# Three stages on one core: single input buffers, two g buffers, and the logits and slot products one step earlier

## The diff under test

q, k, v get one buffer each instead of two, and g two instead of three. The normalized attention output uses the softmax scores' buffer. The space holds eight weight pieces instead of two, and all places of weight pieces form one ring of 37. On each engine the order inside a step is new: g of a tile is half transposed in its own step, the logits, their sums and the running maximum follow in the next step, and the slot products in the one after that, early. The product of w_out and phi accumulates over the blocks of the model dimension in one bank and is transposed, instead of four partial products being copied and summed. VectorE instead of ScalarE rounds the first quarter of w_in.

```diff
+        qT = sb("qT", [P, HP * P])
+        kw = sb("kw", [P, HP, C, SLOTK])
+        v_in = sb("v_in", [P, C, HP, D + 1])
...
-        early = sb("early", [P, 2048])
+        early = sb("early", [P, 8192])
         wout = sb("wout", [P, FT, DM])
-        g = sb("g", [P, 3, F])
+        g = sb("g", [P, 2, F])
...
+        xn = sc
...
+            def load_qk(n):
+                need(sp, sc_psum, n)
+                sp.dma_start(qT[:, :], qT_d[n // T, n % T]).then_inc(q_ready, 16)
+                sp.dma_start(kw[:, :, :, :], kw_d[n // T, n % T]).then_inc(k_ready, 16)
+
+            def load_v(n):
+                need(sp, o_psum, n)
+                sp.dma_start(v_in[:, :, :, :], vw_d[n // T, n % T]).then_inc(v_ready, 16)
...
+            for n in range(2, N):
+                load_qk(n)
+                load_v(n)
+                if n == 2:
+                    sp.wait_ge(w_lo_done, FC)
+                if n < 4:
+                    for c in range(4):
+                        load_quarter(n - 2, c)
+                if n == 4:
+                    sp.wait_ge(wp_psum, 1)
+                if n in (4, 5):
+                    for f in (2 * n - 8, 2 * n - 7):
                         sp.dma_start(wout[:, 4 * f:4 * f + 4, :], w_out[:, 4 * f:4 * f + 4, :]).then_inc(wout_ready, 16)
-            for b in range(1, B):
-                for t in range(T):
-                    sp.wait_ge(o_psum, b * T + (t - 1))
-                    load_qk(b, t)
-                    load_v(b, t)
-
-            for stage in range(15):
-                if stage == 0:
+
+            for i in range(EARLY, 60):
...
-                mm(l_bank(n)[:, 2 * P + NS:2 * P + 2 * NS], dT[0:NS, :], ident[0:NS, 0:NS],
-                   start=True, stop=True).then_inc(dk_psum, 1)
+                transpose(mb[:, 2 * P + NS:2 * P + 2 * NS], dT[0:NS, :]).then_inc(dk_psum, 1)
...
-            def wp_product(f):
-                pe.wait_ge(woT_ready[f], 16)
-                need(pe, wp_part, f - 1)
-                for kd in range(KD):
-                    i = mm(wp_bank[f % 2][NS * kd:NS * kd + NS, :], phi_s[:, kd, :], woT[:, f, kd, :], start=True, stop=True)
-                i.then_inc(wp_psum, 1)
-
-            def wp_sums(f):
-                pe.wait_ge(wp_part, max(f + 1, 3))
+            def wp_product(kd):
+                pe.wait_ge(woT_ready[kd], 16)
+                for f in range(FC):
+                    i = mm(sl[NS * f:NS * f + NS, :], phi_s[:, kd, :], woT[:, kd, f, :], start=kd == 0, stop=kd == KD - 1)
+                if kd == KD - 1:
+                    i.then_inc(wp_psum, 1)
+
+            def wp_turns():
+                pe.wait_ge(wp_row, 1)
                 for j in range(4):
-                    i = mm(sl[:, P * f + NS * j:P * f + NS * j + NS], wp_parts[:, f, j * P:j * P + P], srep[:, 0:NS],
-                           start=True, stop=True)
-                if f == FC - 1:
-                    i.then_inc(wps_psum, 1)
+                    i = transpose(mb[:, j * P:j * P + P], wp_rows[:, j * P:j * P + P])
+                i.then_inc(wpT_psum, 1)
...
                 if here:
                     hidden(*here, 0)
+                if prev2:
+                    d_transpose(*prev2)
                 if nxt:
                     scores(*nxt)
                 if second:
                     wp_product(2)
-                if prev2 and not last:
-                    if known and n == 2:
-                        pe.wait_ge(wp_sb, 1)
-                    logits(*prev2)
-                if prev:
-                    g_transposes(*prev, 0)
-                if here:
-                    hidden(*here, 1)
-                if second:
                     wp_product(3)
                 if prev:
-                    g_transposes(*prev, 1)
+                    g_transposes(*prev, 2)
                 if prev2:
-                    add_quadrants(*prev2)
+                    slots(*prev2)
+                if here:
+                    hidden(*here, 1)
+                if prev:
+                    g_transposes(*prev, 3)
                 if nxt:
                     p_transposes(*nxt)
                 if here:
                     hidden(*here, 2)
+                if first:
+                    wp_product(0)
+                if second:
+                    wp_turns()
                 if nxt:
                     attend(*nxt)
                 if prev:
-                    g_transposes(*prev, 2)
-                if drain:
-                    g_transposes(*prev, 3)
-                if prev2:
-                    d_transpose(*prev2)
-                if drain:
+                    if known and n == 1:
+                        pe.wait_ge(wp_sb, 1)
                     logits(*prev)
-                if second:
-                    wp_sums(0)
-                    wp_sums(1)
+                if here:
+                    g_transposes(*here, 0)
                 if here:
                     hidden(*here, 3, range(0, KD // 2))
                 if nxt:
                     x_transposes(*nxt)
-                if prev and not drain:
-                    g_transposes(*prev, 3)
-                if here:
+                if prev:
+                    add_quadrants(*prev)
+                if here:
+                    g_transposes(*here, 1)
                     hidden(*here, 3, range(KD // 2, KD))
                 if first:
-                    wp_product(0)
                     wp_product(1)
-                if second:
-                    wp_sums(2)
-                    wp_sums(3)
-                if prev2:
-                    slots(*prev2)
 
...
+            def wp_row_copy():
+                act.wait_ge(wp_psum, 1)
+                A(wp_rows, sl[:, :], ACT.Copy).then_inc(wp_row, 1)
 
...
                     inverse(FC * n - 1, 1)
                     inverse2(FC * n - 1, 1)
-                if known and n == 2:
-                    wp_copy()
                 if here:
                     hidden_reads(*here, 0)
                 if first:
                     w_high(3)
-                if prev2:
-                    part_copy(*prev2)
                 if prev:
-                    gT_copy(*prev, 0)
+                    gT_copy(*prev, 2)
                 if nxt:
                     softmax_exp(*nxt)
+                if known and n == 1:
+                    wp_row_copy()
                 if here:
                     inverse(FC * n, 0)
                     inverse2(FC * n, 0)
-                if here:
                     hidden_reads(*here, 1)
                 if prev:
-                    gT_copy(*prev, 1)
+                    gT_copy(*prev, 3)
                 if nxt:
                     pT_copy(*nxt)
-                if drain:
-                    gT_copy(*prev, 2)
-                    gT_copy(*prev, 3)
-                if prev2:
-                    dispatch_exp(*prev2)
-                if here:
-                    hidden_reads(*here, 2)
-                if prev and not drain:
-                    gT_copy(*prev, 2)
                 if here:
                     inverse(FC * n + 1, 1)
                     inverse2(FC * n + 1, 1)
+                if known and n == 1:
+                    wp_copy()
+                if here:
+                    hidden_reads(*here, 2)
+                if prev:
+                    part_copy(*prev)
+                if here:
+                    gT_copy(*here, 0)
                 if nxt:
                     x_high(*nxt)
-                if prev and not drain:
-                    gT_copy(*prev, 3)
-                if here:
-                    hidden_reads(*here, 3)
+                if here:
                     inverse(FC * n + 2, 0)
                     inverse2(FC * n + 2, 0)
+                    gT_copy(*here, 1)
+                if prev:
+                    dispatch_exp(*prev)
+                if here:
+                    hidden_reads(*here, 3)
 
...
-                    need(dve, slot_psum, b * T + t - 2)
-                V.scalar_tensor_tensor(out=g[:, t % 3, 512 * f:512 * f + 512], in0=tt[:, e, :], scalar=pc[:, 0:1],
+                    need(dve, slot_psum, b * T + t - 1)
+                V.scalar_tensor_tensor(out=g[:, t % 2, 512 * f:512 * f + 512], in0=tt[:, e, :], scalar=pc[:, 0:1],
                                        in1=qq[:, e, :], op0=ALU.add, op1=ALU.mult).then_inc(g_done, 1)
 
...
                 here, nxt, prev, prev2 = (tile(o) for o in (0, 1, -1, -2))
                 second = known and n == 1
+                if prev2:
+                    d_copy(*prev2)
                 if prev:
                     activation(*prev, 3)
-                if second:
-                    wp_copy(0)
-                    wp_copy(1)
                 if nxt:
                     softmax_max(*nxt)
                 if here:
                     cubic(*here, 0)
                 if first:
                     w_low(3)
-                if second:
-                    wp_copy(2)
+                if prev2:
+                    accumulate(*prev2)
```

(142 more changed lines are left out.)

81 lines of the change are left out of this document (25 added, 56 removed).

## The program it belongs to

```python
x = attention(q, k, v, mem_k, mem_v)         # chunks of 32, windows of 8 + 56 keys -> (3072, 512)
h = x @ w_in                                  # 512 -> 2048
g = (a0 + a1*h + a2*h*h + a3*h*h*h) / (1 + |b0|*|h| + |b1|*h*h + 1e-6)
x = g @ w_out                                 # 2048 -> 512
logits = x @ phi                              # 32 slots: 8 experts of 4
d = softmax(logits, over rows); slot_input = d.T @ x
for e in range(8):                            # w1[e] 512 x 1024, w2[e] 1024 x 512
    slot_out[e] = relu(slot_input[e] @ w1[e]) @ w2[e]
out = softmax(logits, over slots) @ slot_out
```

## Where the time went without the edit

| | us |
|---|---|
| median of 3 runs | 555.74 (553.39 to 555.97) |
| the profiled execution, its time | 553.14 |
| its span | 551.4 |
| TensorE busy | 517.7 (94%) |
| VectorE busy | 445.9 (81%) |
| ScalarE busy | 409.9 (74%) |
| TensorE clock granted, mean | 0.985 |

### Its profile

One profiled execution on the slowest core, in us unless ns is written; L12 is line 12 of the kernel. 1 busy time (PEld: TensorE's weight loads), 2 busy tenths in 40 slices (PEclk: granted clock), 3 DMA queues, 4 the chain that ended last, 5 costly groups with the idle time before them and its releaser, 6 DMA issues.

```text
span 551.4 us, 15811 instructions
## 1 busy us (share of the span) xinstructions
PE 517.7 (94%) x6560; PEld 379.6 (69%) x6560; DVE 445.9 (81%) x827; ACT 409.9 (74%) x775; POOL 0.2 (0%) x4
## 2 busy tenths in 40 slices
PE   2889999999999999999999999999999999679993
PEld 1657877777877787778777877877787777424552
DVE  2998889999998899899989999989899899551243
ACT  3776888889888888888888889888888888511122
POOL 0000000000000000000000000000000000000000
PEclk9999999999999999999999999999999999879997
DMA  8950692023203211320222032203211158998998
GB/s 348 425 237 2 216 356 100 3 97 98 77 23 97 97 56 44 99 97 23 77 99 97 3 97 97 88 12 99 97 39 61 45 188 303 413 348 343 412 411 366
DMA packets 23398, 85.29 MB, mean 155 GB/s; under 512 B 2592, under 2 KB 2720, under 8 KB 21408
## 3 DMA queue, kind: packets, MB, share of 16 engines
q1 hardware_dynamic: 23184, 84.09, 40.9%
q10 hardware_dynamic: 144, 0.20, 0.1%
HBM read 77.99 MB, written 6.29 MB: 153 GB/s over the span
## 4 chain that ended last, share of the span: by engine, by line
PE 89%; DVE 5%; issue 2%; ACT 2%; DMA 1%; SPq 0%; DVEq 0%; ACTq 0%
PE hb L404 17%; PE hb L406 16%; PE hb L405 16%; PE gb L343 9%; PE sl L452 4%; PE mb L428 4%; PE at L343 4%; PE at L381 3%; PE at L357 3%; PE mb L443 1%; PE hb L619 1%; PE at L581 1%; PE hb L581 1%; PE sl L567 1%; PE mb L436 1%
## 5 line engine op out<-in xcount | busy, mean ns | idle before, releaser
L404 PE MATMUL hb<-w_hi,x_hi 128*128 128x512 f32 x384 | 162.7, 424 | 1.8 <-DVE x_lo L886 1.8
L406 PE MATMUL hb<-w_hi,x_lo 128*128 128x512 f32 x384 | 152.0, 396 | 0.0
L405 PE MATMUL hb<-w_lo,x_hi 128*128 128x512 f32 x384 | 151.7, 395 | 0.0
L404 PEld LDWEIGHTS hb<-w_hi,x_hi 128*128 128x128 f32 x384 | 72.7, 189 | 33.5 <-issue 18.5
L406 PEld LDWEIGHTS hb<-w_hi,x_lo 128*128 128x128 f32 x384 | 72.4, 188 | 16.9
L895 DVE SCALAR_TENSOR_TENSOR qq<-h,bm,ab 128x512 f32<-128x512 f32 x96 | 71.9, 749 | 12.6 <-ACT h L700 12.6
L405 PEld LDWEIGHTS hb<-w_lo,x_hi 128*128 128x128 f32 x384 | 72.9, 190 | 12.0
L698 ACT ACTIVATE hs<-hb 128x512 f32<-128x512 f32 x96 | 56.6, 589 | 29.4 <-PE hb L406 29.2
L705 ACT ACTIVATE qq<-qq,cq 128x512 f32<-128x512 f32 x96 | 69.8, 728 | 10.5 <-DVE qq L895 10.3
L900 DVE SCALAR_TENSOR_TENSOR tt<-tt,cst,hs 128x512 f32<-128x512 f32 x96 | 72.2, 752 | 3.4
L910 DVE SCALAR_TENSOR_TENSOR g<-tt,cst,qq 128x512 f32<-128x512 f32 x96 | 71.6, 748 | 2.0
(11 more groups left out here) (154 smaller groups left out, 551.5 us busy)
## 6 DMA issues: line engine op xcount, KB each, us to landing
place<-w SPq DMA_DIRECT2D x60, 512.0 KB, 8.2
v_in<-v_windows SPq DMA_DIRECT2D x24, 520.0 KB, 5.3
kw<-k_windows SPq DMA_DIRECT2D x24, 512.0 KB, 4.7
qT<-q_t SPq DMA_DIRECT2D x24, 256.0 KB, 3.1
wout<-w_out_t SPq DMA_DIRECT2D x4, 1024.0 KB, 20.8
wout<-w_out SPq DMA_DIRECT2D x4, 1024.0 KB, 10.2
g<-w_in SPq DMA_DIRECT2D x3, 1024.0 KB, 9.2
out_dram<-o_c SPq DMA_DIRECT2D x6, 512.0 KB, 5.4
```

The costliest lines, as they stand in the source:

```text
L404: mm(o, x_hi[:, p, xs], w_hi[:, f, kd, :], start=kd == 0, stop=False)
L405: mm(o, x_hi[:, p, xs], w_lo[:, f, kd, :], start=False, stop=False)
L406: i = mm(o, x_lo[:, p, xs], w_hi[:, f, kd, :], start=False, stop=kd == KD - 1)
```

## Forecast, written ahead of the run

The prediction took TensorE to bound the kernel in the tile loop. From 555.7 us, plus 5.5 for the loop, minus 6.5 for end and start, it reached 554.7, near 555.0 us, range 549 to 561.5.

## Measured

The kernel now needs 0.53% less time.

The changed kernel took 551.76 us (median of 7 runs, 550.97 to 554.18) against 555.47 us before (553.39 to 556.35), so the medians are 3.7 us apart. The ratio of the runs is 0.9947, 95% interval 0.9930 to 0.9965; that is 2.9 us (1.9 to 3.9) and not the quotient of the two medians.

The account below looks back on a forecast made before the run.

Parts of the forecast that it names:

- At the start some 2.5 us in all: First steps: four copies of w_out x phi leave VectorE and the first rounding leaves ScalarE, gaining some 2.5 us.
- The slot products will wait for dk: Tile loop: slot products, now early in the step, need dk, whose VectorE copy stands behind the last chunk's cubic.
- 0.3 us more than a step takes, 5.5 us in all: Tile loop: the turn through x_hi, late chunk and dk takes 19.1 us against 18.78, costing about 5.5 us over 21 steps.
- Takes almost no TensorE work out of a step: Tile loop: the change moves TensorE work and removes almost none from a step of 18.78 us.
- About 4 us go at the end: Behind the last tile: second-last tile out of the way and last g a good 1 us earlier, gaining about 4 us.
- The weight stream does not hold the gain back: At the end: six more weight pieces held before, 3.1 MB or 7.6 us at 410 GB/s, so the stream follows.

## Review

### Why the time was inside the range, and where the forecast went wrong

**The main cause of the measured 3.7 us is the new product of w_out and phi in the first two steps.** The old way copied four partial products with VectorE and summed them in 32 matmul instructions, 3.7 us of TensorE, with a wait of 0.8 us for one of the copies. The new way is four transposes, 0.6 us. It also puts a part of the product ahead of the first step's x_T transposes (of the attention output, on TensorE), where TensorE had waited 1.28 us and then waited 0.31. The kernel before with only this took 551.09 us beside 554.60 us (ratio 0.9929, 0.9904 to 0.9954), and with the first rounding on VectorE added 550.99 us beside 555.81 us (0.9907, 0.9871 to 0.9942). The whole change took 551.76 us beside 555.47 us (0.9947, 0.9930 to 0.9965). So everything else in it, the new order of the steps, the single buffers and the eight held pieces, added up to nothing or a small loss. The whole change without the new product was not run.

**"At the start some 2.5 us in all": too small by half.** With the start changed alone the third step's attention products came 5.3 us earlier (70.97 to 65.69 us). The term that was mis-sized is the old sums: I counted the copies that leave VectorE and gave the small matmuls hardly anything. They have 32 columns each and took 117 ns apiece on TensorE, and beside each the profile shows a load of 128 by 128 weights of 192 ns. In the whole change only 2.4 us can be seen at that place. About 2 us of the difference is work that the new order does earlier (half of g's transposes, a transpose of d, slot products). The rest is lost in the first steps: the wait for x_T was 0.74 instead of 0.39 us, the first wait for dk, the softmax weights that VectorE copies for the slot products, took 0.2 us, and the first hidden chunk took 0.5 us longer, since eight of its products took 0.63 us instead of 0.39, against five with the start changed alone. The profile shows a granted clock of 1.00 there in both, so the cause of that stays open.

**"The slot products will wait for dk": right, and the loop is real. "0.3 us more than a step takes, 5.5 us in all": wrong.** The turn was built from these terms: x_T to x_hi, its rounding by ScalarE, 0.64 us, ScalarE's work up to the last of the four hidden chunks 3.0, from its first read to the end of its cubic 3.75, dk 0.24, TensorE to the next x_T 11.5, in all 19.1 us. Measured after: 0.64, 2.79 (392.21 to 395.00), 3.75, 0.24, and 11.38 (398.99 to the next x_T transposes at 410.37). That these add up to a step, 18.8 us, shows nothing by itself: they follow events once around. What shows that the loop sets the step is that nothing in it is slack. ScalarE works without a pause from x_hi to the last chunk, VectorE's pauses in its cubic are waits for ScalarE, and TensorE waits for dk and then works without a pause up to the next x_T. The mis-sized terms are ScalarE's share, 0.2 us too long (the exponentials of dk took 0.53 us, priced at 0.7), and TensorE's stretch, 0.1 us too long. The sum does not fit its own terms either: 0.3 us over 21 steps is 6.3 us, not 5.5.

TensorE waits 0.22 us in each step but also has that much less work in it, 18.56 us, so the step stayed at 18.78 us. Most of this, 0.16 us, is the transpose of d, now one instruction instead of two: from its start to the next 0.17 instead of 0.33 us. "Takes almost no TensorE work out of a step" was the second error here: that little is what hid the loop. With the slot products moved behind the second hidden chunk the wait in the loop went, the step fell to 18.56 us and the time to 548.11 us. The wait for dk therefore costs 0.22 us a step, some 5 us up to the end of the loop. The medians are 3.6 us apart.

**"About 4 us go at the end": wrong.** From the last hidden product to the transposes of acc, the sum of the slot products, it was 16.67 us before and 16.22 after. The forecast had the last g a good 1 us earlier and less work behind it. Measured from the last hidden product, the last transposes of g came after 6.45 us before and 6.37 after, and from there to acc it took 10.22 and 9.85 us. I took the slot products of the second-last tile to be out of the way, and missed that dk's copy on VectorE stands behind the cubic of the last chunk there too, which ScalarE starts to read only at 468.02 us: TensorE stood still for 3.00 us. Then it ran at half its clock: four windows of 4 us from 472 us on were granted 0.50, that is 1.2 GHz, and the slot products took 1.94 instead of 1.06 us. The Trainium skill ("TensorE: Matmul & The Clock Gate", Part 1) says that the clock gate passes either half or all pulses and that activity releases it. The windows at 0.50 and 1.00 agree, and so does the fall from 1.00 to 0.50 within 1 us, while TensorE stood still.

With dk copied ahead of the last cubic, the last transposes of g came after 5.26 us and the stretch took 13.8 us. But then TensorE idled 2.76 us for the last g, the low clock stayed in part, and the time, 551.01 us, is not separated from 551.76. A pair of executions prices this stretch only roughly. The order of the changed kernel, with two pieces held ahead, took 14.9 us at a mean clock of 0.79 from 468 to 500 us, against 16.2 at 0.63. The old order took 16.7, 17.6 and 18.5 us at 0.84, 0.79 and 0.73. And a shorter stretch is not yet a gain: the slot products, logits and sums of earlier tiles and a part of g's transposes, over 3 us of TensorE's work, now stand ahead of the last hidden product instead of behind it. At the same clock, 0.79, the new order's stretch was 2.7 us shorter, less than what was moved out of it. So no gain at the end is shown; the forecast had 4 us.

**"The weight stream does not hold the gain back": right as far as tested.** With only two pieces held ahead the kernel took 551.45 us, against 551.76 us with eight.

**That the time fell inside the range was in part luck.** The range was 12.5 us wide, and errors cancelled. The loop was forecast 5.5 us too dear and the start 2.8 us too cheap, 8.3 us together, but the forecast of 555.0 us missed by only 3.2 us. The other 5 us, an estimate from these differences, are the 4 us that were promised at the end and did not come, and 1 us that the new order lost in the first steps.

The new order is not without worth. With the slot products behind the second hidden chunk and dk copied first in the last step the kernel took 547.18 us beside 554.60 us (ratio 0.9847, 0.9822 to 0.9872). Against the changed start alone (0.9907) that is probably about 3 us more.

**Still open.** The new order by itself, on the old start, was not run: it needs the product of w_out and phi in the second step, and the old way has it in the third. Its value is known only by difference. With the slot products moved, acc's transposes came 5.4 us earlier than after, and the two profiled executions were 5.6 us apart (553.74 and 548.16 us), but the medians only 3.6: the profiled execution of the changed kernel was 2.0 us above its median. Executions of one kernel differ by up to 6 us. With two pieces held ahead the fastest took 548.02 us at a mean granted clock of 0.986, the slowest 553.98 us at 0.973. Why the granted clock differs is not known.

### What to carry to other kernels

Where work is moved between steps of a pipeline, follow the loop through all engines and add it up from the rows: each wait in it stands behind whatever precedes it in that engine's list. Do the same for the last step, where the same copy stands behind the same work. A wait of a few tenths of a microsecond on the busy engine can cancel exactly the work that was saved, and then the step length alone shows nothing; look for a new releaser in front of the engine's instructions. Work that is only done earlier shortens the end by itself and is no gain. And price the one-time work of the first steps from rows: 32 matmul instructions with 32 columns each took 3.7 us here.

### What the runs showed of the hardware that was not expected

A float32 matmul instruction with 32 moving columns against 128 by 128 weights took 107 ns from one to the next (16 in 1.71 us, 51.59 to 53.30), about as long as a 128 by 128 transpose at 110 ns (four in 0.44 us, 391.57 to 392.01). The transpose of a 32 by 128 block for dk took 0.17 us in transpose mode (397.15 to 397.32) against 0.33 us as a product with the identity (391.63 to 391.96), which is two instructions instead of one. The Trainium skill ("TensorE: Matmul & The Clock Gate", Terms) calls transpose mode on trn2 four times faster for FP32; here it is about two times, and the measurement decides.

The granted clock behind the loop differed between kernels whose TensorE idle times are alike: from 468 to 500 us it averaged 0.63 in the kernel after and 0.79 with two pieces held ahead, which has the same wait of 3.00 us. So a single profile's end is a poor witness for a difference of 2 us.
